# A windowed mix and ELU MLP on one core: another order of the prologue, with VectorE mixing 480 of block 0's 768 columns and unread products on TensorE

**Profiler page.** How to read it: one execution, slowest core, us unless ns; L and a number is a source line. 1 busy time by engine, 2 the same in 40 slices (tenths; PEclk the granted TensorE clock), 3 DMA queues, 4 the chain that set the end, 5 groups by cost and what they waited for, 6 DMA issues and landing times.

```text
span 1150.2 us, 32110 instructions
## 1 busy us (share of the span) xinstructions
PE 1126.9 (98%) x12848; PEld 1031.2 (90%) x12848; DVE 921.6 (80%) x1463; ACT 885.1 (77%) x1517; POOL 807.4 (70%) x368
## 2 busy tenths in 40 slices
PE   4999999999999999999999999999999999999998
PEld 3788999999999999999999999999999999999997
DVE  7887878787877878878888787878778888787776
ACT  5677878777787777777777777777787777777775
POOL 8988766678666688666787666786666887667410
PEclk9999999999999999999999999999999999999999
DMA  7232123332123221133321133221222211331100
GB/s 226 79 94 73 51 67 93 93 93 66 38 83 93 93 88 58 41 93 93 93 72 53 61 93 93 93 66 41 80 93 93 92 62 33 93 93 55 56 15 15
DMA packets 60759, 88.04 MB, mean 77 GB/s; under 512 B 7208, under 2 KB 40484, under 8 KB 60704
## 3 DMA queue, kind: packets, MB, share of 16 engines
q1 hardware_dynamic: 60704, 87.43, 24.9%
HBM read 62.63 MB, written 24.77 MB: 76 GB/s over the span
## 4 chain that ended last, share of the span: by engine, by line
PE 93%; DVE 4%; ACT 1%; POOL 1%; issue 0%; DMA 0%; DVEq 0%
PE acc L930 48%; PE slot L915 45%; DVE g_lo L843 1%; POOL xt_lo L510 1%; DVE slot L837 1%; DVE slot L831 0%; POOL prod L481 0%; ACT em L679 0%; DVE em L826 0%; ACT em L674 0%; ACT g_hi L691 0%; DMA wg<-in_weight_gen_dram 0%; ACT em L684 0%; DVE wout L790 0%; DVE acc L760 0%
## 5 line engine op out<-in xcount | busy, mean ns | idle before, releaser
L930 PE MATMUL acc<-wout,g_hi 64*128 64x384 f32 x4096 | 545.9, 343 | 4.3 <-ACT g_hi L691 4.1
L930 PE MATMUL acc<-wout,g_lo 64*128 64x192 f32 x4096 | 375.6, 260 | 0.8 <-DVE g_lo L843 0.4
L930 PEld LDWEIGHTS acc<-wout,g_lo 64*128 64x128 f32 x4096 | 372.8, 184 | 3.8 <-DVE g_lo L843 2.7
L930 PEld LDWEIGHTS acc<-wout,g_hi 64*128 64x128 f32 x4096 | 333.3, 187 | 23.6 <-issue 2.7
L843 DVE TENSOR_TENSOR g_lo<-slot,g_hi 128x512 fp32r<-128x512 f32 x512 | 343.9, 688 | 4.9
L691 ACT ACTIVATE g_hi<-slot 128x512 fp32r<-128x512 f32 x512 | 305.2, 596 | 52.9 <-DVE slot L837 26.6
L674 ACT ACTIVATE em<-slot 128x512 f32<-128x512 f32 x352 | 209.1, 594 | 150.5 <-PE slot L915 150.4
L837 DVE SCALAR_TENSOR_TENSOR slot<-em,slot 128x512 f32<-128x512 f32 x352 | 245.0, 696 | 89.7 <-ACT em L684 89.6
L510 POOL TENSOR_TENSOR xt_lo<-x_raw,xt 128x512 fp32r<-128x512 f32 x93 | 118.7, 1290 | 280.1 <-ACT xt L667 280.1
L471 POOL TENSOR_TENSOR prod<-xwin,probs 128x5376 f32<-128x5376 f32 (+2 forms) x34 | 297.5, 8754 | 5.6 <-POOL probs L466 5.0
L684 ACT ACTIVATE em<-em 128x512 f32<-128x512 f32 x352 | 222.7, 633 | 11.2
(11 more groups left out here) (56 smaller groups left out, 406.3 us busy)
## 6 DMA issues: line engine op xcount, KB each, us to landing
xwin<-in_x_dram SPq DMA_DIRECT2D x29, 960.0 KB, 5.6
x_raw<-turned_dram SPq DMA_DIRECT2D x186, 128.0 KB, 2.6
out_dram<-outs SPq DMA_DIRECT2D x32, 384.0 KB, 2.6
turned_dram<-turned SPq DMA_DIRECT2D x124, 96.0 KB, 4.2
wg<-in_weight_gen_dram SPq DMA_DIRECT2D x32, 112.0 KB, 2.5
xwin<-in_x_dram SPq DMA_DIRECT2D x2, 768.0 KB, 4.1
win_raw<-in_moe_w_in_dram SPq DMA_DIRECT2D x24, 64.0 KB, 3.3
wout_raw<-in_moe_w_out_dram SPq DMA_DIRECT2D x4, 384.0 KB, 4.7
```

Of the source, the lines that this page charges most:

```text
L930: last = pe.matmul(acc[t][:, cols], g[rows, f % GBUFS, chunk(t)], wout[rows, f, 0:cols.stop - cols.start], start=(f == 0 and g is g_hi and ...
```

**Old kernel.**

- time, median of 3 runs: 1152.55 us (1151.46 to 1152.63)
- profiled execution: 1151.96 us, span 1150.2 us
- busy share of the span: TensorE 98%, VectorE 80%, ScalarE 77%, GpSimd 70%
- chain that ended last: TensorE 93%, VectorE 4%, ScalarE 1%, GpSimd 1%
- TensorE busy from 0 to 20 us / 20 to 40 us / 60 to 80 us: 6.31 / 17.41 / 19.82 us

**Reference program.**

```python
# x: 4 x 4096 x 192, weight_gen: 4 x 4096 x 8 x 7, w_in: 192 x 2048, w_out: 2048 x 192, all float32
w = softmax(weight_gen, axis=-1)                  # with the maximum taken off, and 1e-9 added to the sum
x_pad = np.concatenate([zeros(B, 6, D), x], axis=1)
x_unf = x_pad[:, arange(S)[:, None] + arange(7)]  # the token and its 6 predecessors
mixed = np.einsum('bshk,bskhg->bshg', w, x_unf.reshape(B, S, 7, 8, 24))
h = mixed.reshape(B * S, 192) @ w_in
g = np.where(h > 0, h, np.exp(np.minimum(h, 0)) - 1)   # ELU
out = g @ w_out
```

**Change tried.** Block 0's columns are cut at 480 of 768 in place of 384: VectorE mixes the first 480 columns, GpSimd the last 288. The mixed rows are kept once with their first piece again behind the last, so that a transpose reads two neighbouring pieces k and k+1; the upper half of the partitions then holds the pieces rotated by one, and w_in's rows and the reloads from DRAM are rotated to match. All four tiles are transposed before the first products. The loads come in another order and with longer rows, the weight chunks f are numbered by halves of the hidden columns, block 1's softmax is done earlier (its subtraction on GpSimd), and the splits of the later weights come one pair later. In block 0 only pairs 0, 6 and 7 take the ELU's minimum first on VectorE (before: 0 and 4 to 7), block 1's copies on ScalarE follow pair 7 instead of pair 6, its turn on VectorE comes after the ELU of pair 5, and the second products of pair 7 precede block 1's first products. Ahead of the first second products TensorE does 16 matmuls into acc whose values nobody reads.

```diff
+    FEWER = PAIRS // 2 - 2
...
-        SPLIT_AT = {0: ("out", 1), 1: ("in", 2), 2: ("out", 2), 3: ("in", 3), 4: ("out", 3)}
-        LOW_AT = {m + 1 if m < PAIRS // 2 else m + 2: part for m, part in SPLIT_AT.items()}
+        SPLIT_AT = {1: ("out", 1), 2: ("in", 2), 3: ("out", 2), 4: ("in", 3), 5: ("out", 3)}
+        LOW_AT = {m + 1: part for m, part in SPLIT_AT.items()}
...
-        def low_first(m):
-            return m == 0 or m >= PAIRS // 2
+        def low_first(b, m):
+            return m == 0 or m >= (PAIRS - 2 if b.first else PAIRS // 2)
...
-            return {6: (0, PIECES)} if b.first else {5: (0, PIECES)} if number(b) == 1 else {4: (0, 1), 5: (1, PIECES)}
+            return {7: (0, PIECES)} if b.first else {5: (0, PIECES)} if number(b) == 1 else {4: (0, 1), 5: (1, PIECES)}
...
+        CUT = VECTOR_TILES * heads + heads // 2
+        UNREAD = 8
...
 SyncE: loads
-            sp.dma_start(wg[:, 0, :], wg_v[:, tokens_of(0):tokens_of(0) + TILES, :]).then_inc(s_wg[0], 16)
-            early = halo + VECTOR_TILES
+            for q in range(2):
+                at = tokens_of(q)
+                sp.dma_start(wg[:, q, :], wg_v[:, at:at + TILES, :]).then_inc(s_wg[q], 16)
+            early = halo + VECTOR_TILES + 1
             at = tokens_of(0) - halo
             sp.dma_start(xwin[:, 0, 0:early, :], x_v[:, at:at + early, :]).then_inc(s_xfirst, 16)
             sp.dma_start(xwin[:, 0, early:, :], x_v[:, at + early:at + WINDOW, :]).then_inc(s_x[0], 16)
-            sp.dma_start(wg[:, 1, :], wg_v[:, tokens_of(1):tokens_of(1) + TILES, :]).then_inc(s_wg[1], 16)
-            win_v = w_in.rearrange("(k i) (m h c) -> h i k m c", i=REST, h=2, c=P)
+            win_v = w_in.rearrange("(k i) (h n) -> h i k n", i=REST, h=2)
             def load_win(a):
+                cols = WIN_PARTS[a]
+                sp.dma_start(win_raw[0:REST, :, cols], win_v[0, :, :, cols]).then_inc(s_win[a], 16)
+                sp.dma_start(win_raw[REST:P, 0:PIECES - 1, cols], win_v[1, :, 1:PIECES, cols]).then_inc(s_win[a], 16)
+                sp.dma_start(win_raw[REST:P, PIECES - 1, cols], win_v[1, :, 0, cols]).then_inc(s_win[a], 16)
...
             load_win(0)
-            load_win(1)
-            load_wout(0)
             at = tokens_of(1) - halo
             sp.dma_start(xwin[:, 1, :, :], x_v[:, at:at + WINDOW, :]).then_inc(s_x[1], 16)
+            load_wout(0)
+            load_win(1)
             load_wout(1)
...
 SyncE: reloads of the turned x, every block
-                        for at in (0, REST):
-                            sp.dma_start(x_raw[at:at + REST, k, :],
-                                         turned_dram[q, k * REST:(k + 1) * REST, :]).then_inc(s_back[k], 16)
+                        for h in range(2):
+                            piece = (k + h) % PIECES
+                            sp.dma_start(x_raw[h * REST:(h + 1) * REST, k, :],
+                                         turned_dram[q, piece * REST:(piece + 1) * REST, :]).then_inc(s_back[k], 16)
...
 GpSimd: block 0's mix
+            pool.wait_ge(s_fmax[1], 1)
+            nc.gpsimd.tensor_tensor(rows(probs[:, 1, :]), rows(wg[:, 1, :]), spread(first_max[:, ROWS:], kernel),
+                                    ALU.subtract).then_inc(s_fshift[1], 1)
...
-            products(0, VECTOR_TILES, TILES)
-            pair_sums(zero, VECTOR_TILES)
-            last_sums(zero, VECTOR_TILES)
+            products(0, CUT, ROWS)
+            pair_sums(zero, CUT)
+            last_sums(zero, CUT)
...
 ScalarE: prologue
             first_exp(0)
+            first_exp(1)
             hi_half("in", 0)
             mirror("in", 0)
+            hi_half("out", 0)
+            for t in range(TILES):
+                hi_of_tile(t)
             hi_half("in", 1)
-            for t in range(VECTOR_TILES):
-                hi_of_tile(t)
-            act.wait_ge(s_vmix, VMIX)
             mirror("in", 1)
-            first_exp(1)
-            hi_half("out", 0)
+            act.wait_ge(s_xlo, TILES)
             mirror("out", 0)
-            for t in range(VECTOR_TILES, TILES):
-                hi_of_tile(t)
...
 VectorE: the mix runs over CUT rows of weights (end = CUT * group = 480 columns); its last sums
-            for h in range(2):
-                nc.vector.tensor_tensor(first_mixed[:, 0:VECTOR_TILES * PIECES, h, :],
-                                        total.rearrange("p (k c) -> p k c", c=REST),
-                                        prod[:, kernel - 1, 0:end].rearrange("p (k c) -> p k c", c=REST),
-                                        ALU.add).then_inc(s_vmix, 1)
+            nc.vector.tensor_tensor(first_wide[:, 0:VECTOR_TILES, 0:d_model], by_tiles(total, VECTOR_TILES, d_model),
+                                    by_tiles(rest, VECTOR_TILES, d_model), ALU.add)
+            nc.vector.tensor_tensor(first_wide[:, VECTOR_TILES, 0:PART], total[:, at:end], rest[:, at:end], ALU.add)
+            nc.vector.tensor_tensor(first_mixed[:, 0:VECTOR_TILES + 1, PIECES, :], by_tiles(total, VECTOR_TILES + 1, REST),
+                                    by_tiles(rest, VECTOR_TILES + 1, REST), ALU.add).then_inc(s_vmix, 1)
...
+            first_scale(1)
             low_half("in", 0)
-            for t in range(VECTOR_TILES):
+            for t in range(TILES):
                 lo_of_tile(t)
-            first_shift(1)
             low_half("in", 1)
-            first_scale(1)
             low_half("out", 0)
-            for t in range(VECTOR_TILES, TILES):
-                lo_of_tile(t)
...
                     softmax_step("rec", m)
-                    if m == turn_at(b) and b.has_next:
+                    if m == turn_at(b) and b.has_next and not b.first:
                         turn(b)
...
                         elu(b, two)
...
+                        if b.first and m == turn_at(b):
+                            turn(b)
...
 TensorE
-                    twice = first_mixed[:, t * PIECES + k, :, :].rearrange("p h c -> p (h c)")
-                    last = pe.transpose(tile_bank(t)[:, k, :], twice, ident[:])
+                    two_pieces = first_mixed[:, t, k:k + 2, :].rearrange("p h c -> p (h c)")
+                    last = pe.transpose(tile_bank(t)[:, k, :], two_pieces, ident[:])
...
+            def unread_products(times):
+                for _ in range(times):
+                    for h, rows in enumerate(HALVES):
+                        pe.matmul(acc[h], win_hi[rows, 0, chunk(0)], xt[rows, 0, 0, :], start=True, stop=True)
...
                 if m == 0 and b.first:
+                    pe.wait_ge(s_wlo, 3)
+                    unread_products(UNREAD)
                     pe.wait_ge(s_ghi, 2)
...
-            for k in range(2):
-                tiles = range(k * VECTOR_TILES, (k + 1) * VECTOR_TILES)
-                if k == 1:
-                    pe.wait_ge(s_add, ADDS)
-                    pe.wait_ge(s_wlo, 2)
-                for t in tiles:
-                    transposes(t)
-                tokens = slice(k * N // 2, (k + 1) * N // 2)
-                if k == 0:
-                    pe.wait_ge(s_wlo, 1)
-                for m in range(2):
-                    if k == 0 and m == 1:
-                        pe.wait_ge(s_xlo, VECTOR_TILES)
-                    pe.wait_ge(s_xhi, VECTOR_TILES * (k + 1))
+            for t in range(VECTOR_TILES):
+                transposes(t)
+            pe.wait_ge(s_add, ADDS)
+            for t in range(VECTOR_TILES, TILES):
+                transposes(t)
+            pe.wait_ge(s_wlo, 1)
+            for m in range(2):
+                for k in range(2):
+                    tokens = slice(k * N // 2, (k + 1) * N // 2)
+                    if m == 0:
+                        pe.wait_ge(s_xhi, VECTOR_TILES * (k + 1))
                     half_products(0, m, range(2 * PIECES), tokens)
-                    pe.wait_ge(s_xlo, VECTOR_TILES * (k + 1))
+                    if m == 0:
+                        pe.wait_ge(s_xlo, VECTOR_TILES * (k + 1))
                     half_products(0, m, range(2 * PIECES, PASSES), tokens)
...
-                    elif b.has_next:
+                    if n == PAIRS and b.first:
+                        second_products(b, m)
+                    if n == PAIRS and b.has_next:
                         pe.wait_ge(s_split, b.count(CHUNKS, CHUNKS - 2))
                         half_products(1 - q, 0, range(PASSES), copied=b)
...
-                    second_products(b, m)
+                    if not (n == PAIRS and b.first):
+                        second_products(b, m)
```

More of the change, by code:

```diff
@@ L169, in windowed_mix_elu_mlp @@
         s_xfirst = sem("s_xfirst")
-        s_fsoft = sem("s_fsoft")
+        s_fmax = [sem(f"s_fmax{q}") for q in range(2)]
+        s_fshift = [sem(f"s_fshift{q}") for q in range(2)]
+        s_fsum = [sem(f"s_fsum{q}") for q in range(2)]
         s_fexp = sem("s_fexp")
@@ L224, in ems @@
         def ems(b, m):
-            return b.count(EMS, sum(1 if low_first(k) else 2 for k in range(m)))
```

(107 more changed lines are left out.)

32 lines of the change are left out of this document (15 added, 17 removed).

**Forecast.** TensorE, busy 98% of the span, was taken to set the time, with steady blocks unchanged. About 4 us gained up front less 0.5 us at block 1 gave 3.5 us: 1149.0 us forecast, range 1145.5 to 1152.2 us.

**After the run.** Run time stayed within half a per cent, up by 0.38%.

The changed kernel took 1156.20 us (median of 11 runs) beside 1152.21 us for the kernel before on the same chips: 1.0038 of its time, with a 95% interval of 1.0027 to 1.0048. It is slower by about 4 us. The profiled execution has a span of 1154.3 us instead of 1150.2 us, so it shows the same 4 us. The eleven executions are not alike: five at a mean granted clock of 0.999 took 1153.84 to 1156.12 us, six at 0.996 or 0.997 took 1156.20 to 1159.44 us. The profiled one (1156.12 us) is among the first five, so in the other six the clock takes more than its trace shows.

The account below looks back on a forecast made before the run.

Parts of the forecast that it names:

- The clock's fall goes: Block 0, after the first second products: 16 unread matmuls keep TensorE's clock up, saving about 3.2 us of lost work.
- An earlier first ELU: Block 0's start: all four tiles transposed in one go about 2 us sooner, first ELU starting about 1 us sooner.
- forecast lead of 4 us: Front of block 0: the filled wait, the clock staying up and the earlier start together offer about 4 us.
- I take 0.5 us off: Hand-over to block 1: later copies and a less hidden first ELU of block 1 take back 0.5 us.
- The way to the other side: Blocks 0 and 1: low-clock unread products, clock falling anyway, late copies costing 2 us: 1155 us; slower by over 0.2%: 0.08.

**Why the prediction was wrong.**

1149.0 us was forecast and 1156.2 us measured. The main cause of the measured outcome is the hand-over from block 0 to block 1, where two edits act together: pair 7's second products put ahead of block 1's first products, and ScalarE's copies of block 1's x put behind pair 7. With both of them undone the kernel took 1151.66 us in place of 1156.20 us. Either of them that stays is enough to keep most of the loss: with that order undone but the copies still behind pair 7, the kernel took 1155.70 us, and with the copies undone alone 1157.59 us. The order as the only change to the kernel before made 1157.54 of 1152 us; the later copies were not tried as the only change.

**The clock's fall goes: right, but not for the reason given.** The forecast took 3.2 us for the work lost at clocks of 0.50 and 0.86 between 25 and 35 us, and said that 16 unread matmuls would hold the clock up. The clock was 1.00 in both windows after, and from the first second products to pair 3's first products TensorE took 6.29 us instead of 8.86, which is 2.57 us less. But with only the prologue kept and without these matmuls it was 1.00 as well in the profiled execution, and the time was 1150.65 beside 1150.27 us with them. They may still do a little: the mean granted clock of the eleven executions was 0.997 to 1.000 without them and 0.999 or 1.000 with them. What else differs is the new order of the prologue, which does both pairs' first products in one run and leaves a wait of 1.49 us where 2.51 us stood. That the shorter wait is the reason was not tried, and the length of a wait alone does not decide it: in the changed kernel the clock stayed at 1.00 behind waits of 1.53 and 1.40 us and fell behind waits of 1.16 and 0.59 us. The Trainium skill describes such a clock ("TensorE: Matmul & The Clock Gate", section "What's actually happening"): a gate halves the clock or passes it in full by how busy the engine was recently. The rows agree with its two levels, 2.4 and 1.2 GHz: the same six matmuls of 512 columns take 0.88 us at a granted clock of 1.00, and took 1.53 us at 0.50 in the kernel before (at 27.41 us).

**An earlier first ELU: it came, but gained nothing.** The forecast had it about 1 us sooner, and ScalarE's first exponential did start at 20.33 us instead of 21.21. But VectorE's minimum for the same pair came at 21.44 us, behind two splits of weights, beside 21.24 before, and ScalarE waited 1.24 us for it; TensorE's first real second products started at 24.87 us beside 24.76 before. The transposes came at 14.65 us instead of the 14.0 forecast: VectorE waited 0.98 us for x, whose load is now issued behind that of block 1's softmax weights. GpSimd was done at 16.11 instead of 14.5 us; it too waited for x, and started at 7.33 instead of 5.94 us. How long x takes differs between executions: with the same loads the transposes came at 14.11 to 16.47 us in six traces. Of the forecast lead of 4 us, 2.46 us stood at pair 3, all of it gained after the first second products.

**"I take 0.5 us off": the step that failed.** Both costs were named, the later copies and the ELU less hidden, and were given 0.5 us together; the traces show 6.3 us between pair 7 of block 0 and pair 3 of block 1, and undoing the two edits gave back 4.5 us. Three things were left out of the sum. First, pair 7's second products do not fill the wait for xt_lo: they have a wait of their own, for pair 7's g_hi, and done first they bring it to the front (1.40 us). In the kernel before, block 1's first products filled exactly that wait. Second, behind block 1's first products TensorE now had one group of first products (2.1 us) to cover block 1's first ELU and the output sums behind it, instead of that group and pair 7's second products (4.4 us); the rest showed as waits of 1.16 and 0.59 us. Third, behind these waits the clock fell at a new place, 1.7 us of work in the profiled execution. With the order undone and the copies left late, the loss had another form: a wait of 1.41 us for the copies, and a clock of 0.50 to 0.75 from 55 to 70 us that took about 4 us of work. That fall began before the wait for the copies, behind one of 1.52 us for pair 6's g_hi, so whether and how the late copies bring it stays open; in that kernel's six executions the mean clock was 0.995 to 0.997, with both edits undone 0.998 to 1.000.

**The rest of the lead went in block 0's body.** With the hand-over undone the kernel still took 1151.66 us; with the body undone too, and only the prologue kept, it took 1150.27 us. So the prologue is worth 1.9 us at the end, and the other edits to the body take about 1.4 us of that. The traces show a path for it, which was not tried piece by piece. One pair later than before, VectorE's split of the last part of w_in stands in front of pair 5's ELU and block 1's turn and takes 2.71 us (1.25 with only the prologue kept); TensorE waits 1.22 us for it, and the turn starts at 47.04 us in place of 43.62. The split of the last part of w_out, in pair 6 in both kernels, takes 2.58 us in place of 1.93, ahead of pair 6's ELU, and TensorE waits 1.53 us for pair 6's g_hi in place of 0.87. The forecast had no term for the splits.

**The way to the other side** was forecast at 1155 us, close to the time, but by unread products at the low clock, a fall of the clock that stays, and copies 2 us late. The unread products ran at the full clock (16 in 2.00 us) and the fall at 25 us was gone; only the late copies in it are borne out, as one of the two edits. That the number was near is luck.

**What to carry to other kernels.**

At a hand-over, list for each engine what it has left to do during each wait, and move no work before asking which later wait that work covers: here the same matmuls in another order cost 5.5 us, without one instruction more. A lead at the front reaches the end only if the chain that feeds the next block moves with it; follow that chain (turn, reload, copies, split) and the engine queues in front of it, not TensorE alone. And try a remedy without itself: the unread products stood beside a reordering, and without them the time was 0.4 us away, inside the spread of the executions.

**What the runs showed of the hardware that was not expected.**

VectorE's split of 768 columns with both inputs in SBUF (L815) took from 0.95 us to 5.12 us in these traces, for the same shape. The long ones run beside GpSimd. The one of 5.12 us began at 28.93 us inside four GpSimd sums that ran back to back, as the timeline of the kernel with the copies undone shows, and ended at 34.05 us, 0.8 us behind the last of them:

```profile
27.60 5.64 POOL L500 TENSOR_TENSOR prod<-prod 128x576 f32<-128x576 f32 x4
```

A split with one input in PSUM (L811) took 0.95 us in the changed kernel at 20.57 us, under GpSimd's products from 16.72 to 27.42 us. The Trainium skill states this ("SBUF — State Buffer", section "Who interferes with whom"): a VectorE instruction with two SBUF inputs contends with a GpSimd instruction that reads SBUF. The traces agree, with 0.95 beside 2.58, 2.71 and 5.12 us. Not every split beside GpSimd is long: with only the prologue kept, the one that began at 29.23 us took 0.96 us amid the same kind of sums (27.88 to 34.26 us).
